# Preparing half of the gate and value weights inside tile 0, with reordered norm arithmetic and attention

## The edit

**Loads.** Every gate/value piece has a landing place of its own: the region of `wc_hi` that will hold its sums' high parts (`w_raw[u]`), and the sums are formed in the same region of `wc_lo` (`w_sum[u]`); both are later overwritten in place. w_out's three pieces have a place each (two in `gs`, one in `xo_lo`). None of these loads waits any more. The order on SP is now:

```diff
-                if G == 5:
-                    gv_piece(1)
-                if G in (9, 12, 15, 18):
-                    gv_piece(G // 3 - 1)
-                if G in (10, 13):
-                    v_tile(0, (G - 10) // 3)
-                if G == 17:
-                    wo_piece(0)
-                    wo_piece(1)
-                if G == 21:
-                    wo_piece(2)
+                if G in (5, 8):
+                    gv_piece(G // 3)
+                if G in (10, 12):
+                    v_tile(0, G // 2 - 5)
+                if G in (7, 13, 14):
+                    wo_piece((7, 13, 14).index(G))
+                if G in (18, 20, 22):
+                    gv_piece(G // 2 - 6)
```

**Weights.** `EARLY = 3` pieces are prepared among the groups, as before but with the casts split: `piece_hi` scales and casts the three plain blocks, `sum_hi` casts the sums after the plain blocks' low parts are done. The other three are prepared in units 0 to 2 of tile 0. ACT:

```diff
+            def piece_hi(u):
+                act.wait_ge(piece_in[u], 32)
+                part = w_raw[u][:, :].rearrange("p (s h f) -> p h s f", s=2, h=H)
+                for h in range(H):
+                    last = nc.scalar.activation(part[:, h, :, :], part[:, h, :, :], ACT.Copy, scale=gcol[:, h:h + 1])
+                last.then_inc(scaled, 1)
+                act.wait_ge(scaled, u + 1)
+                for i, (h, half) in enumerate(((0, 0), (1, 0), (1, 1))):
+                    last = nc.scalar.activation(wc_hi[:, u, i, :, :], gv_block(u, h, half), ACT.Copy)
+                last.then_inc(w_a_hi, 1)
+
+            def sum_hi(u):
+                act.wait_ge(w_a_lo, u + 1)
+                act.wait_ge(w_summed, u + 1)
+                nc.scalar.activation(wc_hi[:, u, 3:7, :, :]..., w_sum[u][:, :], ACT.Copy).then_inc(w_sum_hi, 1)
...
                     silu(G, gs[:, 0, :], gs[:, 0, :], c21_done)
+                    if s == 0 and u < UNITS - EARLY:
+                        piece_hi(EARLY + u)
...
                     hid_high(G, 1, vs[:, 2, :], mul_done, 2 * G + 1)
+                    if s == 0 and u < UNITS - EARLY:
+                        sum_hi(EARLY + u)
```

POOL forms the four sums (`sum_piece`) before `hid_low(G, 0)` and the sums' low part (`sum_lo`, two instructions) in the next unit; in tile 0 the plain blocks' low parts are formed by DVE (three subtractions of 128x256):

```diff
@@ gpsimd, tiles
                         hid_low(G - 1, 3, vs[:, 1, :])
+                    if s == 0 and 0 < u <= UNITS - EARLY:
+                        sum_lo(EARLY + u - 1)
                     if more and u == 0:
                         vt_low(s + 1, 0)
...
+                    if s == 0 and u < UNITS - EARLY:
+                        sum_piece(EARLY + u)
                     hid_low(G, 0, vs[:, 3, :])
+                    if G == UNITS * TILES - 1:
+                        continue
                     multiply(G, 1, vs[:, 2, :], gs[:, 2, :], c22_done)
                     multiply(G, 2, vs[:, 0, :], gs[:, 0, :], c21_done)
@@ vector, tiles, second phase
                     combine(q, s1, s1, ps_p, p4_mm, c21_done)
...
+                    if s == 0 and u < UNITS - EARLY:
+                        piece_lo(EARLY + u)
                     combine(q, u2, u2, ps_q, p3_mm, c12_done)
```

```diff
+            def mix_x0():
+                b11, b21, b12, b22 = (xf[:, k, :] for k in range(4))
+                dve.wait_ge(x_turned, 1)
+                dve.wait_ge(x0_turned, 2)
+                nc.vector.tensor_tensor(t2[:, :], ps_first[0][:, :], b11, ALU.subtract).then_inc(x_mixed, 1)
+                dve.wait_ge(x_mixed, 1)
+                dve.wait_ge(x_split, 1)
+                nc.vector.tensor_tensor(b11, ps_first[1][:, :], t2[:, :], ALU.subtract).then_inc(x_mixed, 1)
+                nc.vector.tensor_copy(b22, ps_first[1][:, :]).then_inc(x_turned, 1)
+                dve.wait_ge(x_turned, 2)
+                nc.vector.tensor_tensor(b12, b22, ps_first[0][:, :], ALU.subtract).then_inc(x_mixed, 1)
+                dve.wait_ge(x_mixed, 3)
+                late_low(0, T2)
+                dve.wait_ge(x_split, 2)
+                nc.vector.tensor_tensor(b21, b21, b11, ALU.subtract).then_inc(x_mixed, 1)
+                for i in LATE[1:]:
+                    late_low(0, i)
@@ tensor
             raw_scores(GROUPS + 1, 2)
+            raw_scores(GROUPS + 2)
             pe.wait_ge(norms_read, 1)
             spread(0, ps_first[0][:, P:])
...
+            turn_x0(0)
             raw_scores(GROUPS + 9)
-            turn_x0(0)
             raw_scores(GROUPS + 10)
             turn_x0(1)
             raw_scores(GROUPS + 11)
-            pe.wait_ge(x_turned, 2)
+            pe.wait_ge(x_mixed, 3)
```

**Matrix of batch 1.** It is kept in `a1` (over `rq_b`, `q_diag` and `s_norm`) and no longer written over `a`. Its exponentials stand in unit 4 of tile 1 instead of unit 5, `attention_hi(1)` in unit 4 and `attention_lo(1)` in unit 5 of tile 2 instead of unit 2 of tile 4, and the attention piece there is no longer cut in two:

```diff
                             if s + 1 == EDGE and piece == 3:
-                                attend(s + 1, piece, ps_x, (0,)).then_inc(a_free, 1)
                                 pe.wait_ge(a_done, 2)
-                                attend(s + 1, piece, ps_x, (1,)).then_inc(x_mm, 1)
-                            else:
-                                attend(s + 1, piece, ps_x).then_inc(x_mm, 1)
+                            attend(s + 1, piece, ps_x).then_inc(x_mm, 1)
```

More of the change, by code:

```diff
@@ L500, in _ @@
             hid_low(G, 2, vs[:, 0, :])
-            hid_low(G, 3, vs[:, 1, :])
         @block.tensor
@@ L701, in _ @@
             G = UNITS * TILES - 1
-            for item in range(4):
+            for item in (0, 2, 1, 3):
                 for c in range(H):
@@ L946, in add_squares, with inv_sqrt @@
                     nc.vector.tensor_tensor(acc, acc, sqr[w][:, 0:n * C], ALU.add).then_inc(acc_done, 1)
-            def inv_sqrt(y, m, n, done, base, parts=(0, 1)):
-                a, c, e = (nw[:, s, 0:n] for s in range(3))
-                at = [0 if 0 in parts else 5]
+            def inv_sqrt(y, m, n, done, base, work, parts=(0, 1, 2, 3)):
+                a, c, e = (work[:, s, 0:n] for s in range(3))
+                at = [(0, 2, 5, 8)[parts[0]]]
                 def link(ins):
```

302 lines of the change are left out of this document (167 added, 135 removed).

## The computation

```
qn = q / (norm(q, axis=tokens) + 1e-6);  kn likewise
s  = kn.T @ qn / tau                      # 256 x 256 per batch
a  = exp(s - max(s)) / (sum + 1e-9)       # softmax over the last axis
x  = v @ a                                # 6016 x 256 per batch
```

```
xn  = x / sqrt(mean(x*x, axis=-1) + 1e-6) * rms_g
g   = xn @ w_gate
out = (silu(g) * (xn @ w_val)) @ w_out
```

## The kernel as it stood

| | |
|---|---|
| median of the runs | 1278.46 us |
| profiled execution, its own time | 1281.47 us |
| its span in the profile | 1279.7 us |
| PE busy | 1236.8 us |
| DVE busy | 833.3 us |
| POOL busy | 829.5 us |
| ACT busy | 665.1 us |
| HBM read / written | 52.95 MB / 23.59 MB |

### One profiled run, no edit

The page is one execution under the profiler, slowest core; times in us unless marked ns, Lnnn a source line. Parts: engine busy times, 40 slices in busy tenths (PEclk is TensorE's granted clock), DMA queues, the critical chain, the costliest instruction groups (busy, mean ns, idle before and its releaser), DMA issues.

```text
span 1279.7 us, 16560 instructions
## 1 busy us (share of the span) xinstructions
PE 1236.8 (97%) x5736; PEld 1037.4 (81%) x5736; DVE 833.3 (65%) x1415; ACT 665.1 (52%) x1292; POOL 829.5 (65%) x660
## 2 busy tenths in 40 slices
PE   8788998999999999999999999999999999999997
PEld 7776786888788888878788788788788788788897
DVE  4777767666656757756756656666666666666654
ACT  6686553455554464455455455455455454554442
POOL 3643655757767767757856856856856856856754
PEclk9989998999999999999999999999999999999999
DMA  9962021113112113103013013014013013011101
GB/s 353 335 216 82 2 68 32 34 33 67 34 34 67 33 33 67 34 17 84 20 31 83 17 34 82 17 34 83 17 32 85 14 29 81 10 37 38 24 10 26
DMA packets 168598, 77.63 MB, mean 61 GB/s; under 512 B 146498, under 2 KB 162370, under 8 KB 168514
## 3 DMA queue, kind: packets, MB, share of 16 engines
q1 hardware_dynamic: 168514, 76.57, 22.7%
HBM read 52.95 MB, written 23.59 MB: 60 GB/s over the span
## 4 chain that ended last, share of the span: by engine, by line
PE 79%; POOL 9%; issue 5%; DVE 3%; ACT 2%; DMA 1%; SPq 0%; DVEq 0%; ACTq 0%; POOLq 0%
PE ps_rp L507 32%; PE ps_out L507 25%; PE ps_qx L507 18%; PE ps_out L521 4%; POOL vs L448 3%; POOL xo_lo L435 3%; POOL hid_lo L441 3%; DMA raw<-in_k_dram 1%; ACT xo_hi L810 1%; DVE sqr_acc L946 0%; DVE nw L962 0%; DVE vt_lo L1056 0%; DVE nw L961 0%; DVE sqr_acc L989 0%; DVE vs L1098 0%
## 5 line engine op out<-in xcount | busy, mean ns | idle before, releaser
L441 POOL TENSOR_TENSOR hid_lo<-vs,hid_hi 128x512 fp32r<-128x512 f32 (+1 forms) x288 | 388.0, 1364 | 173.7 <-ACT hid_hi L827 173.6
L507 PE MATMUL ps_rp<-xo_hi,wc_hi 128*128 128x512 f32 (+1 forms) x720 | 283.1, 393 | 16.1 <-DVE gs L1098 7.2
L827 ACT ACTIVATE hid_hi<-vs 128x512 fp32r<-128x512 f32 (+1 forms) x288 | 173.1, 618 | 228.2 <-POOL vs L448 141.7
L507 PE MATMUL ps_rp<-xo_lo,wc_hi 128*128 128x512 f32 (+1 forms) x720 | 278.9, 387 | 0.0
L507 PE MATMUL ps_rp<-xo_hi,wc_lo 128*128 128x512 f32 (+1 forms) x720 | 278.4, 387 | 0.0
L1098 DVE TENSOR_TENSOR gs<-gs,ps_rp 128x512 f32<-128x512 f32 (+1 forms) x216 | 145.6, 674 | 182.0 <-PE ps_rp L507 157.9
L507 PE MATMUL ps_out<-hid_hi,wo_hi 128*128 128x512 f32 (+1 forms) x576 | 222.6, 387 | 1.4 <-POOL hid_lo L441 1.4
L507 PE MATMUL ps_out<-hid_lo,wo_hi 128*128 128x512 f32 (+1 forms) x576 | 222.3, 386 | 0.0
L507 PE MATMUL ps_out<-hid_hi,wo_lo 128*128 128x512 f32 (+1 forms) x576 | 222.3, 386 | 0.0
L820 ACT ACTIVATE gs<-gs 128x512 f32<-128x512 f32 (+1 forms) x216 | 134.0, 620 | 135.0 <-DVE gs L1098 132.6
L1098 DVE TENSOR_TENSOR vs<-vs,ps_rp 128x512 f32<-128x512 f32 (+1 forms) x216 | 145.9, 676 | 69.6 <-PE ps_rp L507 53.7
(11 more groups left out here) (122 smaller groups left out, 1824.7 us busy)
## 6 DMA issues: line engine op xcount, KB each, us to landing
io<-in_v_dram SPq DMA_DIRECT2D x88, 128.0 KB, 3.3
out_dram<-out_t SPq DMA_DIRECT2D x88, 128.0 KB, 2.5
raw<-in_q_dram SPq DMA_DIRECT2D x21, 512.0 KB, 6.1
raw<-in_k_dram SPq DMA_DIRECT2D x21, 512.0 KB, 7.0
x_rows<-io SPq DMA_DIRECT2D x20, 512.0 KB, 2.9
io<-x_rows SPq DMA_DIRECT2D x80, 128.0 KB, 2.9
gs<-in_moe_w_gate_dram SPq DMA_DIRECT2D x6, 256.0 KB, 6.6
gs<-in_moe_w_val_dram SPq DMA_DIRECT2D x6, 256.0 KB, 7.2
```

The source lines that it names most:

```text
L441: nc.gpsimd.tensor_tensor(hid_lo[:, item, 0:w], src[:, 0:w], fl(hid_hi[:, item, 0:w]), ALU.subtract)\
L507: last = nc.tensor.matmul(ps, lhs[a], rhs[c], start=start and i == 0, stop=stop and i == 2, skip_group_check=goes_on)
L827: nc.scalar.activation(hid_hi[:, item, 0:w], src[:, 0:w], ACT.Copy).then_inc(hid_hi_done, 1)
```

## A guess before measuring

TensorE, busy 97% of 1279.7 us, bounds the kernel through its gaps and lower clock. Terms -10.6 + 9.6 - 7.9 - 1.6 - 3.7 - 2.1 = -16.3 take 1281.47 to 1265.2, median 1262 us; range 1255 to 1271.

## On the chip

Run time went down by 0.75%.

The changed kernel takes 1270.38 us (median of 6 runs, 1268.45 to 1274.08) against 1279.94 for the kernel before on the same chip (6 runs, 1278.4 to 1282.22): ratio 0.9925, interval 0.9913 to 0.9938, so 9.6 us faster. The forecast was 1262, with a range of 1255 to 1271; the same kernel timed once more (experiment 11) gave 1271.61. The profiled execution took 1269.19 us, its span is 1267.4, 12.3 less than before's 1279.7.

The account below looks back on a forecast made before the run.

Parts of the forecast that it names:

- step 1: Start up to the first full phase: new order of loads, norms, attention pieces and first mix gains 10.6 us.
- step 2: Tile 0, units 0 to 2: preparing a weight piece in each costs 9.6 us, 5.5 of it in unit 0.
- step 3: End of tile 0: batch 1's inverse roots in four parts instead of one block gain 7.9 us.
- Step 4: Tile 1: exponentials a unit earlier, at unit 4 instead of 5, gain 1.6 us.
- Step 5: Batch 1's matrix in its own place, cast and subtraction moved to tile 2: gains 3.7 us.
- Step 6: Last pair: work moved from POOL to VectorE and half 0 stored early gain 2.1 us.
- A: Rival: weight preparation hidden in ACT's and POOL's idle time, tile 0 pays 3 us; 1255 us, chance 0.12.
- B: Rival: every unit preparing a piece in tile 0 pays like unit 0; 1270 us, chance 0.17.
- C: Rival: loads rule the start, each group waits for data until 70 us; 1267 us, chance 0.12.
- D: Rival, slower: PE stays at 1.2 GHz from the first product to unit 2's end; 1288 us, chance 0.04.
- E: Rival: pieces come too late, PE waits for weights at units 3 to 5; 1274 to 1277 us, chance 0.05.
- the sign that I had named for a wrong forecast: Start and tile 0: first product later than 113 us, or gaps in all of units 0 to 2.

Follow-up runs that it names:

- experiment 11: The changed kernel timed again with nothing edited; 1271.61 us.
- experiment 9: Changed kernel with only the load order edited: second half of v's first tile behind raw group 13, two w_out pieces one group later; 1270.19 us.
- Experiment 2: Changed kernel with all six weight pieces prepared among the raw groups, none left for tile 0; 1272.36 us.
- Experiment 3: Changed kernel with batch 1's fold cut in two and moved to the first phases of units 1 and 2; 1268.33 us.
- experiment 12: Third combination: changed kernel's loads, fold parts at unit 0's end and unit 1's first phase, three quarters of x's first norms in unit 2's first phase; 1262.43 us.
- experiment 8: Changed kernel plus split fold, late pieces a unit later, batch 1's matrix low half earlier, new tail order, v's third low half ahead of sum_lo; 1265.15 us.
- Experiment 5: Changed kernel with only the low half of batch 1's matrix moved ahead of the second phase's first combine, tile 2 unit 5; 1269.49 us.

## Afterwards

### Why the prediction was right, and where it was not

The direction held, and so did what each step was said to do; the forecast was 8 us too low. That the time lies inside the range is partly luck: 1270.38 is 0.6 us under its end, the repeat of experiment 11 (1271.61) lies outside, and both lie outside the forecast's own 1257 to 1267. In the profiles the sum of the steps was forecast at -16.3 and came out at -12.3; an error of -3.3 in step 1 and one of +4.2 in step 2 nearly cancel.

**Step 1, start: right in kind, -13.9 for -10.6.** The mis-sized term is the load. I let PE wait 4 us for group 13 and it waited 1.41: v's slow packets may delay that group, but less than I added up, and experiment 9 shows that half of v's tile taken from ahead of it is worth 0.4, as the fold stands right behind. The norms did what the step says. DVE's timeline after has the copy and all eleven links at 0.16 or 0.17 us, this one where the earlier trace rows had 2.27, and the chain from the copy to the diagonal takes 3.7 us instead of 7:

```profile
57.56 0.16 DVE L989 SCALAR_TENSOR_TENSOR nwn<-nwn,nsq 128x4 f32<-128x4 f32 x1
```

The gap ahead of the spreading and the half clock behind it went. The signs I named for the attention pieces (1.2 us of gaps, then about 1.7 ahead of x's transposition) came as 0.68 and 1.19, and the new gap of 1.8 ahead of the first piece did not come. (The times that end at 83 us in the prediction add up to 83.5.) Experiment 2 adds what I had not said: the new order gains nothing at the start while the three pieces are there.

The Trainium skill ("ScalarE: Activation LUTs", section What ACT_TABLE_LOAD costs) adds a drain of 1.38 us to a table load, which I left out. ACT's timeline after has the load and the next instruction right at its end, 100.49 + 1.28: the trace does not agree with such a drain here.

```profile
100.49 1.28 ACT L883 ACT_TABLE_LOAD   x1
101.78 0.20 ACT L883 ACTIVATE warm<-gcol 128x1 f32<-128x1 f32 x1
```

**Step 2, weights in tile 0: this step failed in size, +13.8 for +9.6.** Unit 0 came out at 5.5 as forecast. ACT's and POOL's timelines show the chain that it was worked out from: four sums in a row, 0.74 to 0.80 us each, behind them hid_low and the two multiplies, then the cast of the sums ahead of the snapshot that PE waits for:

```profile
120.32 0.74 POOL L380 TENSOR_TENSOR w_sum<-w_raw 128x256 f32<-128x256 f32 x1
...
124.88 2.96 POOL L453 TENSOR_TENSOR vs<-vs,gs 128x512 f32<-128x512 f32 x2
```
```profile
127.18 1.04 ACT L755 ACTIVATE wc_hi<-w_sum 128x1024 fp32r<-128x1024 f32 x1
128.13 0.58 ACT L835 ACTIVATE gs<-ps_rp 128x512 f32<-128x512 f32 x1
```

Unit 1 cost 6.1 instead of 1.7. I had the fold, the three subtractions, the cast and the snapshot in the right order, and priced the first two too low: 2 us for the subtractions, and the fold for nothing, as it had stood there before. DVE's timeline before (one row) and after (two):

```profile
149.26 3.75 DVE L989 TENSOR_TENSOR sqr_acc<-sqr_acc 128x512 f32<-128x512 f32 x4
```
```profile
140.83 5.08 DVE L1018 TENSOR_TENSOR sqr_acc<-sqr_acc 128x512 f32<-128x512 f32 x4
...
146.55 3.25 DVE L1144 TENSOR_TENSOR wc_lo<-w_raw,wc_hi 128x256 fp32r<-128x256 f32 x3
```

8.3 us in all between three combines, gaps of 1.69, 2.11 and 0.56, and 1.7 lost at half clock: 6.1. The fold grew by 1.33 us, the subtractions took 1.25 more than I gave them, and the clock, which I had put in unit 0, fell here: with my 1.7 this makes 6.0. Experiment 3 took the fold away and unit 1 became 5.3 us shorter; in experiment 12 the part of it that met an idle POOL took 0.72 us, where the same part had taken 1.91 in experiment 8, and the other, beside POOL, 3.48 where it had taken 1.25 in experiment 3. The price is the neighbour on POOL. I had the row for it, gave half of it to the subtractions and none to the fold.
The Trainium skill ("SBUF — State Buffer", section SBUF: two separate sides) has the port pair as a lock for the whole instruction. By it unit 1 would have cost 1.5 us more than my middle value, and I did not take it. The subtractions' 3.25 us for my 2 agree with the page, and so does the fold, whose two inputs lie in SBUF too and for which I had not asked.

The rest of that step, 0.4 for unit 2 and 2 of clock, came out at +2.3, and that the two agree is luck: the clock's stretch came from unit 1's gaps. 0.6 of the 2.3 stand at the start of unit 3 behind ACT's snapshot, 1.2 behind small instructions of x's norms beside POOL's sum_lo (1.22 us for one), and 0.5 in unit 4 behind the first part of the roots, which belongs to step 3.

**Step 3: right, -7.1 for -7.9.** The stall left, gaps of 0.75 and 0.57 at 205 and 208, is the 1.0 allowed and a little more; three of the links took 1.1 to 1.3 us beside POOL. With the 0.5 in unit 4 it is 6.6.

**Step 4: right, -1.8 for -1.6.**

**Step 5: -2.5 for -3.7.** The wait and its clock went, but the moved subtraction took 3.03 us beside POOL, where I had put it at nothing "in VectorE's wait for PE". Experiment 5 gives the 1.2 back.

**Step 6: -1.1 for -2.1.** The stores' block began 1.45 us before PE's end instead of with it, yet the new order brought a wait of 1.75 us for POOL's second low half, which I had put at 0.9. Also wrong: two groups of stores; it is one block again.

**From profile to median.** 4.0 of the 8.4 us are the steps. The rest is the choice of execution: I took off 3.0 for before's profile lying above its median, and after's profile lay 1.2 below its own.

**The rivals.** A (hidden) fell with unit 0. B (each unit like unit 0, 1270 us) has the right number by another cause: units 0 and 1 pay 5.5 and 6.1, unit 2 little. C (loads rule) fell. D (half clock through unit 2) did not happen: two low stretches cost 1.7 each, and the one behind the first product stood in the kernel before too, at 122 us. E fell: PE waited nowhere for a weight.

**The signs.** The first product came at 106.08 (109 forecast), the gap near 53 us was 1.41 (3 to 4), PE's waits for hid_low and for the snapshot at the start of unit 1 were 1.94 and 2.13 (5 together). "Little in units 2 and 3" did not come: gaps of 1.69 and 2.11 stand in the first phase of unit 2. With the gaps in units 0 and 1 this is the sign that I had named for a wrong forecast, and it is where step 2 failed. In tiles 1 to 10 one gap over 0.5 is left, the 0.97 at 414.6.

### What to carry to other kernels

A small VectorE instruction with its operands in SBUF can cost as much as its neighbour on GpSimd (here 0.16 us alone and up to 1.25, in the earlier trace rows 2.27); count a bunch of them between two steps of the main chain at that price and put it where GpSimd waits. A step that stays where it is must be priced again when a new neighbour comes (the fold: 3.75 us, then 5.08; its two parts beside an idle POOL 1.25 and 0.72). Work moved from a start to a pipelined stage is worth the difference of two costs (here 16.5 against 13.4 us), and where in the stage it stands, under a unit that has other work for the bounding engine, decides more than the move itself.

### What the runs showed that was not expected

The same program has two starts. Nine of the profiled kernels share the changed kernel's start instruction for instruction. In seven PE waited 0.44 to 1.41 us for group 13, the clock stayed full, and the first product came at 105.8 to 106.9; in two it waited 1.91 and 1.92, 7 to 10 us at half clock followed, and the first product came at 111.1 and 111.2. A gap alone doesn't say it: in the changed kernel 1.94 us at 125 and 2.13 at 128.8 left the clock full, in experiment 5 half clock began behind 1.98 at the same place. PE's windows in experiments 3 and 8:

```profile
54.40:64.60 10.20, 10.20 (x31) 8.46 (x30) 6.74 (x25) 1.22 (x2) 0.00 (x0) 0.50 0.97 352
```
```profile
56.00:63.00 7.00, 7.00 (x24) 6.04 (x23) 2.52 (x15) 1.19 (x2) 0.00 (x0) 0.52 1.04 396
```

The 5 us between the two may be a large part of the spread of the changed kernel's times (1268.5 to 1275.9 over both timings), but that isn't shown: its own two profiles both have the early first product. Another part lies in the tail: behind the same wait of 1.75 us for POOL's hid_low, the clock stayed full in the changed kernel's first profile and was at half for 3.4 us, at 1261 us, in its second (experiment 11) and in experiment 9; against their own starts PE ended 1.2 and 1.4 us later. The window of experiment 11 and one of the changed kernel at the same place:

```profile
1261.40:1264.60 3.20, 3.20 (x12) 2.96 (x10) 1.04 (x2) 0.00 (x0) 0.00 (x0) 0.50 0.50 108
```
```profile
1260.00:1263.00 3.00, 2.84 (x17) 2.52 (x15) 1.76 (x4) 0.00 (x0) 0.00 (x0) 1.00 0.22 47
```

What makes the load come 0.5 us later in some executions stays open; experiment 12, whose four runs lie within 0.6 us, has the same start and may only have been lucky.
